# Attention and experts on one core: SyncE's loads merged, and a new order of the first loads

**Trace summary.** One profiled execution on the slowest core, in us unless ns is written; L12 is line 12 of the kernel. 1 busy time (PEld: TensorE's weight loads), 2 busy tenths in 40 slices (PEclk: granted clock), 3 DMA queues, 4 the chain that ended last, 5 costly groups with the idle time before them and its releaser, 6 DMA issues. The chain is left out here.

```text
span 1074.3 us, 19204 instructions
## 1 busy us (share of the span) xinstructions
PE 1069.1 (100%) x6687; PEld 965.3 (90%) x6687; DVE 710.1 (66%) x1497; ACT 425.3 (40%) x984; POOL 361.3 (34%) x493
## 2 busy tenths in 40 slices
PE   9999999999999999999999999999999999999999
PEld 7778989989898998989899898989989899898997
DVE  7789876656465665646566564756656687586682
ACT  6998536234161423415142341514334434132220
POOL 3786604223040322304032240403214285154420
PEclk9999999999999999999999999999999999999999
DMA  8772211212111121111112111111211002102002
GB/s 190 193 172 71 60 40 40 61 40 59 40 39 39 39 59 39 59 39 39 40 38 59 39 59 39 39 40 38 59 43 57 24 23 74 40 21 77 22 1 88
DMA packets 93429, 60.04 MB, mean 56 GB/s; under 512 B 32928, under 2 KB 79776, under 8 KB 93376
## 3 DMA queue, kind: packets, MB, share of 16 engines
q1 hardware_dynamic: 92144, 59.02, 19.8%
q10 hardware_dynamic: 1232, 0.33, 0.2%
HBM read 56.94 MB, written 2.40 MB: 55 GB/s over the span
## 5 line engine op out<-in xcount | busy, mean ns | idle before, releaser
L782 POOL TENSOR_TENSOR hl<-kept_c,hh 128x320 fp32r<-128x320 f32 (+1 forms) x128 | 104.9, 820 | 525.0 <-ACT kept_c L983 525.0
L2042 PE MATMUL bank<-w2h,hh 128*128 128x512 f32 x680 | 266.2, 392 | 0.0
L2044 PE MATMUL bank<-w2h,hl 128*128 128x512 f32 x680 | 264.8, 389 | 0.0
L2043 PE MATMUL bank<-w2l,hh 128*128 128x512 f32 x680 | 264.8, 389 | 0.0
L1535 DVE SCALAR_TENSOR_TENSOR acc<-bank,P,acc 128x512 f32<-128x512 f32 x135 | 101.4, 751 | 196.0 <-PE bank L2044 196.0
L1894 PE MATMUL bank<-xh,w1h 128*128 128x320 f32 (+1 forms) x704 | 210.0, 298 | 0.7 <-DVE kept_c L1364 0.7
L1364 DVE TENSOR_TENSOR kept_c<-bank,kept_c 128x256 f32<-128x256 f32 (+1 forms) x440 | 184.1, 454 | 39.0 <-PE bank L1896 35.0
L1896 PE MATMUL bank<-xh,w1l 128*128 128x320 f32 (+1 forms) x704 | 208.3, 296 | 0.0
L1895 PE MATMUL bank<-xl,w1h 128*128 128x320 f32 (+1 forms) x704 | 208.3, 296 | 0.0
L981 ACT ACTIVATE hh<-kept_c 128x256 fp32r<-128x256 f32 (+1 forms) x256 | 113.2, 443 | 156.6 <-DVE kept_c L1364 156.6
L881 ACT ACTIVATE kept_one<-bank 128x256 f32<-128x256 f32 (+1 forms) x88 | 34.8, 395 | 322.6 <-PE bank L1896 322.5
(11 more groups left out here) (162 smaller groups left out, 1434.3 us busy)
## 6 DMA issues: line engine op xcount, KB each, us to landing
raw<-in_moe_w SPq DMA_DIRECT2D x32, 512.0 KB, 3.6
raw<-in_moe_w SPq DMA_DIRECT2D x32, 256.0 KB, 2.8
raw<-in_moe_w SPq DMA_DIRECT2D x64, 128.0 KB, 2.7
bias<-cum_dram SPq DMA_DIRECT2D x14, 256.0 KB, 3.8
raw<-in_moe_w_a SPq DMA_DIRECT2D x12, 256.0 KB, 2.9
raw<-in_moe_w_b SPq DMA_DIRECT2D x24, 128.0 KB, 3.0
raw<-in_moe_w_out SPq DMA_DIRECT2D x6, 512.0 KB, 3.7
bias_tail<-cum_dram SPq DMA_DIRECT2D x16, 144.0 KB, 4.3
```

Of the source, the lines that this page charges most:

```text
L782: pool.tensor_tensor(hl[:, 3 - place, columns(b, s)], src[:, 0:width(s)], hh[:, place, columns(b, s)].bitcast(F32), ALU.subtract).then_inc ...
L2042: pe.matmul(bank, hh[:, place, at], w2h[:, place, :], start=(nth == 0), stop=False)
L2043: pe.matmul(bank, hh[:, place, at], w2l[:, place, :], start=False, stop=False)
L2044: ins = pe.matmul(bank, hl[:, 3 - place, at], w2h[:, place, :], start=False, stop=(nth == 3))
```

**Old kernel.**

- time, median of 3 runs: 1075.63 us (1075.61 to 1076.52)
- span of the profiled execution: 1074.3 us
- PE busy: 1069.1 us (100%)
- DVE busy: 710.1 us (66%)
- ACT busy: 425.3 us (40%)
- POOL busy: 361.3 us (34%)
- DMA, 16 engines, in 0:60 us: 191 GB/s on average
- DMA over the whole span: 56 GB/s on average

**Computes.**

```python
def _attn_ref(q, k, v, s):                 # (2, 8, 576, 64), s: (2, 8, 576)
    scores = scale * np.matmul(q, k.transpose(0, 1, 3, 2))
    cum = np.cumsum(np.maximum(s, 0.0), axis=-1)
    bias = -(cum[:, :, :, None] - cum[:, :, None, :])
    scores = np.where(causal, -1000000000.0, scores + np.minimum(bias, 0.0))
    scores = scores - np.max(scores, axis=-1, keepdims=True)
    attn = np.exp(scores)
    attn = attn / (np.sum(attn, axis=-1, keepdims=True) + 1e-09)
    return np.matmul(attn, v)

def _moe_ref(x, w_gate, w1, w2):           # x: (1152, 512), E = 8, F = 1024
    P = exp(x @ w_gate - max), then 8 rounds of row and column scaling
    for e in range(E):
        out += P[:, e:e + 1] * (np.maximum(x @ w1[e], 0.0) @ w2[e])

def _moe2_ref(x, w_a, w_b, w_out):         # (1152, 512) -> (1152, 512), inner 1536
    return ((x @ w_a) * (x @ w_b)) @ w_out
```

**Change tried.** The warm-up is cut from nine products to seven. For even pairs, the two loads of bias rows (one per head) become one, and so do the two short ones; for every pair the two tail loads become one. The waits follow the new counts. Of the first loads, q of the second pair waits until the first pair's q has landed, k of the second pair comes behind the store of the cumulative sums, and the first v behind the first bias loads. The second unit of expert weights is loaded at p = 5, behind the v of pair 6, instead of at p = 3.

```diff
-WARM_UP = 9
+WARM_UP = 7
...
     def loads_of_bias(p):
-        return 4 * (p // 2) + 2 * (p % 2)
+        return 2 * (p // 2) if p % 2 == 0 else 4 * (p // 2) + 2
...
         def load_rows(p):
             z = p % 2
+            if z == 0:
+                rows = cum_ap[2 * p:2 * p + 2, :].rearrange("(o r) s -> o r s", o=1)
+                for first, n in ((FIRST_KEYS, MAIN), (0, PART)):
+                    sp.dma_start(bias_0[:, :, first:first + n],
+                                 rows[:, :, 0:n].broadcast_to([PART, 2, n])).then_inc(bias_loaded[z], DMA)
+                return
...
         def load_tails(p):
             z = p % 2
-            for r in range(2):
-                sp.dma_start(bias_tail[z][r * TAIL:(r + 1) * TAIL, :],
-                             cum_ap[2 * p + r:2 * p + r + 1, :].broadcast_to([TAIL, S])).then_inc(tail_loaded[z], DMA)
+            sp.dma_start(bias_tail[z][:, :],
+                         cum_ap[2 * p:2 * p + 2, :].rearrange("r (o s) -> r o s", o=1).broadcast_to([2, TAIL, S])
+                         ).then_inc(tail_loaded[z], DMA)
...
-        load_qk(1)
+        sp.wait_ge(q_loaded[0], 2 * DMA)
+        load_nat(0, qf, 1, q_loaded)
         sp.wait_ge(cum_done, 1)
         sp.dma_start(cum_ap, cum_rows[0:HEADS, :]).then_inc(cum_stored, DMA)
-        sp.wait_ge(zero_set, 2)
-        load_v(0)
+        load_nat(1, kf, 1, k_loaded)
         sp.wait_ge(cum_stored, DMA)
         load_tails(0)
         load_rows(1)
+        sp.wait_ge(zero_set, 2)
+        load_v(0)
...
-            if p in (1, 3):
-                load_unit(p // 2, p // 2, w1f[0, :, :, 0, p // 2, :], w1f[0, :, :, 1, p // 2, :])
+            if p == 1:
+                load_unit(0, 0, w1f[0, :, :, 0, 0, :], w1f[0, :, :, 1, 0, :])
...
             if p + 1 < PAIRS:
                 load_v(p + 1)
+            if p == 5:
+                load_unit(1, 1, w1f[0, :, :, 0, 1, :], w1f[0, :, :, 1, 1, :])
...
-            pool.wait_ge(tail_loaded[z], DMA * 2 * (p // 2 + 1))
+            pool.wait_ge(tail_loaded[z], DMA * (p // 2 + 1))
...
-                dve.wait_ge(tail_loaded[z], DMA * 2)
+                dve.wait_ge(tail_loaded[z], DMA)
```

**Estimate beforehand.** It took TensorE's warm-up and first transposes to bound the start, and ScalarE to be fullest later in attention. Start minus 0.6 us, merging 0, weights unit 0: 1075.63 - 0.6 = 1075.0 us, range 1073.9 to 1076.1.

**Outcome.** The kernel now needs 3.0% more time.

The changed kernel took 1108.5 us (median of 5 runs, 1106.51 to 1110.63) against 1076.12 us before (median of 5 runs, 1075.61 to 1076.52): a ratio of 1.0297, with a 95% interval from 1.0286 to 1.0308. It is 3% slower.

A forecast was written before the change was run, and what follows sets the result against it.

The forecast's parts named there:

- merging the row and tail loads is worth nothing directly: Middle of attention: merging frees SyncE's queue of issue time, but no main-chain engine waits for those loads; 0 us.
- two fewer warm-up products free TensorE 0.94 us sooner: Start: at 0.47 us a product, TensorE is free at about 4.4 us instead of 5.3.
- k of the first pair then becomes the limit: Start: the 0.2 us wait for k becomes the limit; without the competing q load, k comes 0.3 to 0.8 us sooner.
- TensorE comes out 0.6 us ahead: Start: k's earlier landing moves ScalarE's first copy, at 6.24 us, and the chain behind it; minus 0.6 us.
- this shift reaches the end: Start to end: the chain runs from engine to engine, so the earlier start should last; minus 0.6 us in all.
- the moved weights unit just fits: Attention: issued behind the v load, it lands around 79 us or sooner, before GpSimd's first read at 80.52 us; 0 us.
- Its strongest way to the slow side: Attention: second pair's k late for its transposes, weights unit late for GpSimd; 1.5 and 1 us lost, 1077.5 us.

**Why the prediction was wrong.**

The main cause: the load of the tail rows (the bias rows of the last 64 queries of two heads), which had been two DMAs, became one that names the two heads as its outermost dimension (2 x 64 partitions x 576), and a DMA so shaped ran on two of the 16 DMA engines. With the tail loads alone split in two again, each with 64 outermost rows, the changed kernel took 1076.6 us instead of 1108.5; with the tail loads alone merged, the kernel before took 1102.5 us instead of 1075.9. That it is the shape and not the merging was shown with one DMA of the same bytes and 16 outermost rows (1078.3 us) and one with 4 (1090.5 us). The Trainium skill says on the page "DMA: Bandwidth & Descriptors", section "Why a DMA increments its semaphore by 16 and not by 1", that a DMA uses the largest number of engines, at most 16, that divides the slowest dimension of both sides; 2 gives two engines and 4 gives four. This case agrees. The DMA share stood at about an eighth of the 16 engines, at 53 GB/s, for 2.8 us on end. The 128 rows of a merged load took 5.8 to 7.4 us with at most 2.1 under way at a time on average, and 3.6 to 5.0 us with at most 3.7 where the outermost dimension was 4. Merging the tail loads in the kernel before took away 240 small packets at the same bytes, as many as eight pairs of loads lose when 2 engines take part in place of twice 16.

How 288 KB on two engines cost 32 us:

- The load itself landed 8.8 us after its issue for the first pair. VectorE waited 2.31 us for it and TensorE 2.41 us for VectorE.
- Loads behind it suffered more than its own reader. Issuing two v loads of 128 KB took SyncE up to 7.46 us instead of 2.00 at most, and the q loads behind them came late: TensorE waited 11.3 us for q over six pairs, where no wait for q stood before. That those issues were held by the two busy engines' queues is the reading that fits and is not shown; the traces show that the long issues came and went with the two-engine loads (2.88 us at most with 16 outermost rows).
- The second unit of expert weights, moved behind the v loads of pair 6, came late: GpSimd stood 6.46 us for it, and TensorE 4.01 us for GpSimd. With the unit alone put back, the kernel took 1103.5 us, 5.0 less. In that trace the wait of 4.01 us is gone, and another of TensorE's waits for GpSimd has grown from 2.0 to 4.9 us.
- TensorE's clock fell to 0.50 (1.2 instead of 2.4 GHz) after the first of the waits. Its busy time was 10.1 us longer than with the tail loads split (1078.5 against 1068.4 us), for the same products; the granted clock by stretches allows 10.4 us at most.

The waits of TensorE on other engines and loads, 21.3 us up to 125 us against 0.2 us before, and the 9.4 us by which its busy time is longer than before (1078.5 against 1069.1 us) account for the 30.4 us by which the span grew.

The steps of the prediction:

- It held that merging the row and tail loads is worth nothing directly, since no engine of the main chain waits for them. This is the step that failed. It looked at who waits before the change, gave the merge 0 us, and did not look at what it did to the shape of the tail load, 64 outermost rows becoming 2. Put into the kernel before alone, the merged tail loads cost 26.6 us; in the changed kernel they are 31.9 of the 32.4 us (1108.5 against 1076.6 us with them split). True was only that the row loads, which kept 128 partitions outermost, did no harm when merged.
- It held that two fewer warm-up products free TensorE 0.94 us sooner, that k of the first pair then becomes the limit, and that TensorE comes out 0.6 us ahead. This was about right. The first transposes started at 4.45 instead of 5.31 us and their second half waited for k. The first scores came 0.3 us sooner in the changed kernel's trace (7.92 against 8.21 us) and 0.6 us sooner with the tails split (7.61 us).
- It held that this shift reaches the end. That failed too, by its size: with the tails split, TensorE was 0.6 us ahead at 16 us and 0.7 us behind at 26 us. The second pair's tail rows were issued 1.2 us later than before, GpSimd waited 3.30 us for them, and TensorE waited 1.02 us for GpSimd's reciprocals. The time was 1.0007 times before, interval 0.9998 to 1.0016: no gain. That the new order of the loads made those rows late is read from the timelines.
- It held that the moved weights unit just fits. With split tails no wait on it shows; with merged tails it was the second loss.
- Its strongest way to the slow side was k of the second pair late by 1.5 us and the weights unit late by 1 us. It had the unit's path right, through GpSimd to the last pair's tail scores, at 1 us instead of 4.01. In the changed kernel the second pair's k came in time. Neither was the main cause.

**What to carry to other kernels.**

Before two loads are merged, write down the outermost dimension of both sides of the new DMA. Against the split loads with their 64 rows, 2 cost 32 us here, 4 cost 14 and 16 under 2. If it is a small number (heads, copies, a leading pair), keep the loads apart or find a shape with more outermost rows, as with the 16 above. Fewer issues are worth less than the other engines: the split loads cost 1.25 us of issue instead of 0.6 and the kernel was 32 us faster. A load that nobody waits for can still stop the queue behind it, so price a change of a load by what is queued behind it; and when a start is brought forward, check that each later load in the same queue moves forward too.

**What the runs showed of the hardware that was not expected.**

- With a DMA on few engines ahead, others took longer to issue: pairs of 128 KB loads took up to 7.46 us in the changed kernel (7.77 us with the weights unit put back), up to 3.53 us with 4 outermost rows and up to 2.88 us with 16.
- Going from 2 to 4 outermost rows took 18.0 us off, and from 4 to 16 another 12.2 us, so even a quarter of the engines was too few here. Twice the engines did not halve the time of a tail load: its 128 rows took 6.5 us on average with 2 outermost rows and 4.2 us with 4.
- Between 15.8 and 20.2 us TensorE ran only two groups, of 0.80 and 0.66 us, and from 20 to 26 us the granted clock stood at 0.50. The kernel with 16 outermost rows, with waits of 1.0 us at most, kept 1.00 throughout attention in its profiled run.
